# Scores of the first four head pairs taken in four array tiles from queries in place, with key decays of two pairs kept in PSUM

## The edit

For pairs 0 to 3 RM, its memset and ScalarE's copies into it are gone. Each score of a level from 1 on is made of 48 products of 64 rows, one for each head and chunk, whose moving operand is read from R in place (32 columns of the right halves); the scores of a level fill two banks, the same ones at every level. So TensorE waits for `update_r` of the level before and for the pick of the level before, and `update_r` waits for the scores of its level. For pairs 0 and 1 GpSimd makes the decays of levels 1 to 4 right behind `update_r` of level 0 and those of level 5 behind level 3; ScalarE copies the odd ones into PSUM (`keep_decays`, banks 4 to 7), and VectorE's `update_k` reads them there. `pick` runs over one more dimension. The transposes of pair 3 wait for the moves of pair 3, and ScalarE does these moves ahead of the copies of pair 2's transposed keys.

```diff
--- before.py
+++ after.py
@@ -126,9 +126,7 @@
         def blocks(buffer):
             return buffer[:, :].rearrange("p (c a m) -> p c a m", c=NCH, a=2)
 
-        cursor[0] = w2_at + BUNDLE
-        RM = sb("RM", [P, 2, 2, NCH, 2, C // 2])
-        assert cursor[0] <= region_f and BUNDLE <= 8 * KD * F1
+        assert w2_at + BUNDLE <= region_f and BUNDLE <= 8 * KD * F1
 
 
         cursor[0] = region_w
@@ -214,10 +212,10 @@
         s_r = [sem(f"s_r{q}") for q in range(NPAIR)]
         s_kw = [sem(f"s_kw{q}") for q in range(NPAIR)]
         s_v = [sem(f"s_v{q}") for q in range(NPAIR)]
-        s_rm0, s_rm = sem("s_rm0"), sem("s_rm")
+        s_rm = sem("s_rm")
         s_uk_dve, s_uk_act, s_ur, s_scores = sem("s_uk_dve"), sem("s_uk_act"), sem("s_ur"), sem("s_scores")
         s_upr, s_upk = sem("s_upr"), sem("s_upk")
-        s_wp_dve, s_wp_pool = sem("s_wp_dve"), sem("s_wp_pool")
+        s_wp_dve, s_wp_pool, s_kd = sem("s_wp_dve"), sem("s_wp_pool"), sem("s_kd")
         s_k = [sem("s_k0"), sem("s_k1")]
         s_picked, s_moved = sem("s_picked"), sem("s_moved")
         s_kt, s_ktsb, s_ktsb3 = sem("s_kt"), sem("s_ktsb"), sem("s_ktsb3")
@@ -285,7 +283,7 @@
 
         def copied(q, lev):
 
-            return 2 * counted(q, NLEV - 1, lev - 1)
+            return 2 * counted(q - LANES, NLEV - 1, lev - 1)
 
         def scores(q):
 
@@ -294,12 +292,14 @@
 
         def right_scores(q, lev):
 
-            at = 2 * (q % 2) + lev % 2 if q < LANES else q % 2
-            return PS[:, at, 0:NC * C].rearrange("p (a c n) -> p a c n", a=2, c=NC)
+            if q < LANES:
+                at = 2 * (q % 2)
+                return PS[:, at:at + 2, 0:NC * C // 2].rearrange("p a (c n) -> p a c n", c=NC)
+            return PS[:, q % 2, 0:NC * C].rearrange("p (a c n) -> p a c n", a=2, c=NC)
 
         def right_queries(q, lev):
 
-            return RM[:, q % 2, lev % 2, :, :, :] if q < LANES else blocks((UR, UK)[lev % 2][q])
+            return blocks((UR, UK)[lev % 2][q])
 
         def tail_bank(q, x):
 
@@ -320,6 +320,13 @@
                 return KW[q][:, 1, :]
             return WP[q][:, wbase(lev):wbase(lev) + (S >> lev)]
 
+        def key_decay(q, lev):
+
+            if lev == 1:
+                return PS[:, 4 + q, 0:S // 4]
+            at = (0, 0, 0, S >> 3, (S >> 3) + (S >> 4), (S >> 3) + (S >> 4) + (S >> 5))[lev]
+            return PS[:, 6 + q, at:at + (S >> (lev + 1))]
+
         def chunk_decay(q, k):
 
             at = wbase(NLEV) + k
@@ -333,6 +340,8 @@
 
             if q < 2 and lev == 0:
                 engine.wait_ge(s_wp_dve, q + 1)
+            elif q < 2:
+                engine.wait_ge(s_wp_pool, 4 * q + lev if lev < NLEV - 1 else 9 + q)
             else:
                 engine.wait_ge(s_wp_pool, step(q, lev) - 2)
 
@@ -502,7 +511,10 @@
                 else:
                     pool.wait_ge(s_upr, step(q, lev - 1))
                     wait_decays(pool, q, lev - 1)
-                    pool.wait_ge(s_rm, copied(q, lev))
+                    if q < LANES:
+                        pool.wait_ge(s_scores, step(q, lev))
+                    else:
+                        pool.wait_ge(s_rm, copied(q, lev))
                 right = split(R[q][:, :], length)[:, :, 1, :]
                 left_decay = decay_of(q, lev).rearrange("p (m two) -> p m two", two=2)[:, :, 0:1]
                 pool.tensor_tensor(right, right, left_decay.broadcast_to([P, S // length // 2, length]), ALU.mult
@@ -550,9 +562,16 @@
                 pool.tensor_tensor(RS[:, of_n], VE[:, of_n], NEGH[:, of_n], ALU.pow).then_inc(s_rs, 1)
 
 
-            for lev in range(NLEV):
+            for q in range(2):
+                update_r(q, 0)
+                for lev in range(1, NLEV - 1):
+                    decays(q, lev)
+            for lev in range(1, NLEV):
                 for q in range(2):
-                    level(q, lev)
+                    update_r(q, lev)
+                if lev == 3:
+                    for q in range(2):
+                        decays(q, NLEV - 1)
                 if lev == 4:
                     for q in range(2, 4):
                         decays(q, 0)
@@ -663,22 +682,21 @@
 
                 length = 1 << lev
                 act.wait_ge(s_upr, step(q, lev - 1))
-                if lev >= 3:
-                    act.wait_ge(s_scores, step(q, lev - 2))
-                elif q >= LANES:
-                    act.wait_ge(s_scores, step(q, 0))
-                elif q >= 2:
-                    act.wait_ge(s_scores, step(q - 2, lev + 2 + lev % 2 * 2))
-                if q < 2 and lev == 1:
-                    act.wait_ge(s_rm0, 1)
+                act.wait_ge(s_scores, step(q, lev - 2 if lev >= 3 else 0))
                 for a in range(2):
-                    rows = slice(HOLD * a, HOLD * (a + 1)) if q < LANES else slice(0, P)
-                    to = right_queries(q, lev)[rows, :, a, :].rearrange("p c (m l) -> p c m l", l=length)
-                    queries = R[q][rows, :].rearrange("p (c m two l) -> p c m two l", c=NCH, two=2, l=length)[:, :, :, 1, :]
-                    if q < LANES:
-                        act.copy(to, queries).then_inc(s_rm, 1)
-                    else:
-                        act.activation(to, queries, ACT.Copy, scale=UCOL[:, HP + a:HP + a + 1]).then_inc(s_rm, 1)
+                    to = right_queries(q, lev)[:, :, a, :].rearrange("p c (m l) -> p c m l", l=length)
+                    queries = R[q][:, :].rearrange("p (c m two l) -> p c m two l", c=NCH, two=2, l=length)[:, :, :, 1, :]
+                    act.activation(to, queries, ACT.Copy, scale=UCOL[:, HP + a:HP + a + 1]).then_inc(s_rm, 1)
+
+            def keep_decays(q, first):
+
+                wait_decays(act, q, 0 if first else NLEV - 2)
+                if first:
+                    act.copy(key_decay(q, 1), by_parity(decay_of(q, 1), 1)).then_inc(s_kd, 1)
+                else:
+                    at = wbase(2)
+                    n = (S >> 2) + (S >> 3) + (S >> 4) + (S >> 5)
+                    act.copy(PS[:, 6 + q, 0:n // 2], by_parity(WP[q][:, at:at + n], 1)).then_inc(s_kd, 1)
 
             def move(q):
 
@@ -835,27 +853,21 @@
 
             prepare(0)
             prepare(1)
-            for lev in range(1, NLEV):
+            for first in (True, False):
                 for q in range(2):
-                    right_blocks(q, lev)
-                if lev in (3, 4):
-                    prepare(lev - 1)
+                    keep_decays(q, first)
+            prepare(2)
+            prepare(3)
             move(0)
             move(1)
-
-            for lev in range(1, NLEV):
-                for q in range(2, 4):
-                    right_blocks(q, lev)
-                if lev == 1:
-                    store_kt(0)
-                    store_kt(1)
-                if lev == 2:
-                    first_state(0)
-                    first_state(1)
+            store_kt(0)
+            store_kt(1)
+            first_state(0)
+            first_state(1)
             store_y(0)
             move(2)
+            move(3)
             store_kt(2)
-            move(3)
             first_state(2)
             store_y(1)
             first_state(3)
@@ -960,7 +972,11 @@
                     dve.wait_ge(s_upk, step(q, lev - 1))
                     dve.wait_ge(s_scores, step(q, lev))
                 left = split(KW[q][:, 0, :], length)[:, :, 0, :]
-                right_decay = decay_of(q, lev).rearrange("p (m two) -> p m two", two=2)[:, :, 1:2]
+                if q < 2 and lev:
+                    dve.wait_ge(s_kd, q + 1 if lev == 1 else q + 3)
+                    right_decay = key_decay(q, lev).rearrange("p (m l) -> p m l", l=1)
+                else:
+                    right_decay = decay_of(q, lev).rearrange("p (m two) -> p m two", two=2)[:, :, 1:2]
                 dve.tensor_tensor(left, left, right_decay.broadcast_to([P, S // length // 2, length]), ALU.mult
                                   ).then_inc(s_upk, 1)
 
@@ -977,11 +993,10 @@
                 else:
                     dve.wait_ge(s_picked, picks(q, lev - 1))
                     cols = slice((1 + lev) * (C // 2), (2 + lev) * (C // 2))
-                    src = right_scores(q, lev).rearrange("p a c n -> p (a c) n")
-                    dve.copy_predicated(AT[q][:, :, :, :].rearrange("p a c (m two l) -> p (a c) m two l", two=2, l=length)[:, :, :, 1, :],
-                                        MASK[:, cols].bitcast(I32).rearrange("p (x m l) -> p x m l", x=1, l=length
-                                                                             ).broadcast_to([P, NCH, C // 2 // length, length]),
-                                        src).then_inc(s_picked, 1)
+                    dve.copy_predicated(AT[q][:, :, :, :].rearrange("p a c (m two l) -> p a c m two l", two=2, l=length)[:, :, :, :, 1, :],
+                                        MASK[:, cols].bitcast(I32).rearrange("p (x y m l) -> p x y m l", x=1, y=1, l=length
```

(16 more changed lines are left out.)

## The computation

```python
def _attn_ref(r, k, v, w, u):          # B, H, S, D = 2, 8, 768, 48
    state = np.zeros((B, H, D, D)); y = np.zeros_like(r)
    for t in range(S):
        kt, vt, rt, wt = k[:, :, t], v[:, :, t], r[:, :, t], w[:, :, t]
        cur = einsum('bhd,bhe->bhde', u[None] * kt, vt)
        y[:, :, t] = einsum('bhd,bhde->bhe', rt, state + cur)
        state = wt[:, :, :, None] * state + einsum('bhd,bhe->bhde', kt, vt)
    return y

def reference(...):
    x = attn_out as (B, S, H * D)
    X = fft over tokens, then over channels; u = x + real(X)      # 768 x 384
    x = u + relu(layernorm(u) @ w_ch1) @ w_ch2                    # hidden 1536
    h = gelu(x @ w_in); a, v = halves of h                        # 1024 -> 2 x 512
    return x + (a * (w_sg @ (layernorm(v) * g_ln) + b_sg)) @ w_out
```

## The kernel as it stood

| | |
|---|---|
| median of 3 runs | 430.04 us (429.86 to 434.77) |
| the profiled execution, span | 427.5 us |
| TensorE (PE) busy | 398.3 us, 93% |
| VectorE (DVE) busy | 261.2 us, 61% |
| ScalarE (ACT) busy | 169.4 us, 40% |
| GpSimd (POOL) busy | 150.4 us, 35% |
| chain that ended last | PE 85%, POOL 4%, issue 4%, DVE 3%, ACT 2%, DMA 2% |
| levels of pairs 0 and 1, then 2 and 3 | first score at 6.65 us, the last of pair 3 over at 52.72 us |
| first product of the transform stage | 64.78 us |

### Its profile

The page is one execution under the profiler, slowest core; times in us unless marked ns, Lnnn a source line. Parts: engine busy times, 40 slices in busy tenths (PEclk is TensorE's granted clock), DMA queues, the critical chain, the costliest instruction groups (busy, mean ns, idle before and its releaser), DMA issues.

```text
span 427.5 us, 10454 instructions
## 1 busy us (share of the span) xinstructions
PE 398.3 (93%) x4324; PEld 377.6 (88%) x4324; DVE 261.2 (61%) x523; ACT 169.4 (40%) x349; POOL 150.4 (35%) x165
## 2 busy tenths in 40 slices
PE   1758889999998999899999999999999999999997
PEld 1757778789997999899989999999899999899996
DVE  4969779889545575355734434114797763697762
ACT  3698446575223665122341112111565220565210
POOL 2989531979702543002000106672026010026000
PEclk9989989999999999999999999999999999999999
DMA  7991237654434000000051393540000003000002
GB/s 254 414 412 43 67 160 234 238 150 145 135 140 134 7 3 3 2 2 2 2 166 57 91 402 87 154 134 2 0 2 1 2 1 109 2 0 2 0 20 92
DMA packets 13080, 41.36 MB, mean 97 GB/s; under 512 B 1512, under 2 KB 5610, under 8 KB 12266
## 3 DMA queue, kind: packets, MB, share of 16 engines
q1 hardware_dynamic: 9648, 24.16, 17.4%
q0 software_dynamic: 1008, 13.01, 7.9%
q10 hardware_dynamic: 2378, 3.54, 2.4%
HBM read 37.16 MB, written 4.72 MB: 98 GB/s over the span
## 4 chain that ended last, share of the span: by engine, by line
PE 85%; POOL 4%; issue 4%; DVE 3%; ACT 2%; DMA 2%; SPq 0%; POOLq 0%; ACTq 0%; DVEq 0%
PE PS L1329 23%; PE PS L1331 22%; PE PS L1330 22%; PE PS L1357 5%; PE PS L1413 4%; POOL R L508 2%; POOL WP L493 2%; DMA R<-r_dram 2%; PE PS L1424 1%; PE PS L1391 1%; PE PS L1378 1%; PE PS L1530 1%; PE PS L1481 1%; PE PS L1523 1%; PE PS L1472 1%
## 5 line engine op out<-in xcount | busy, mean ns | idle before, releaser
L1151 DVE SCALAR_TENSOR_TENSOR HL<-PS,HH 128x384 fp32r<-128x384 f32 x48 | 26.7, 557 | 79.4 <-ACT HH L819 79.4
L819 ACT ACTIVATE HH<-PS 128x384 fp32r<-128x384 f32 x48 | 23.6, 491 | 93.9 <-PE PS L1331 93.7
L1329 PE MATMUL PS<-W2H,HH 128*128 128x384 f32 x144 | 49.9, 346 | 0.0
L1331 PE MATMUL PS<-W2H,HL 128*128 128x384 f32 x144 | 48.2, 335 | 0.0
L1330 PE MATMUL PS<-W2L,HH 128*128 128x384 f32 x144 | 48.2, 335 | 0.0
L1329 PE MATMUL PS<-UTH,W1H 128*128 128x384 f32 x138 | 47.6, 345 | 0.0
L1331 PE MATMUL PS<-UTH,W1L 128*128 128x384 f32 x138 | 46.2, 335 | 0.0
L1330 PE MATMUL PS<-UTL,W1H 128*128 128x384 f32 x138 | 46.1, 334 | 0.0
L508 POOL TENSOR_TENSOR R<-R,WP 128x384 f32<-128x384 f32 x40 | 38.9, 975 | 12.2 <-ACT UR L681 7.5
L964 DVE TENSOR_TENSOR KW<-KW,WP 128x384 f32<-128x384 f32 x40 | 31.2, 781 | 8.5 <-PE PS L1357 8.0
L1331 PE MATMUL PS<-SGH,ZL 128*128 128x384 f32 x96 | 32.1, 334 | 0.0
(11 more groups left out here) (164 smaller groups left out, 987.8 us busy)
## 6 DMA issues: line engine op xcount, KB each, us to landing
KW<-kw_dram SPq DMA_DIRECT2D x6, 768.0 KB, 7.2
RAW<-w_dram SPq DMA_DIRECT2D x12, 384.0 KB, 4.3
R<-r_dram SPq DMA_DIRECT2D x8, 384.0 KB, 6.7
V<-v_dram SPq DMA_DIRECT2D x8, 288.0 KB, 7.0
W1H<-w_dram POOLq DMA_DIRECT2D x1, 2304.0 KB, 9.8
W2H<-w_dram POOLq DMA_DIRECT2D x1, 2304.0 KB, 9.3
SGH<-w_sgt_dram POOLq DMA_DIRECT2D x1, 2304.0 KB, 12.2
RAW<-w_sgt_dram SPq DMA_DIRECT2D x6, 384.0 KB, 3.3
```

The costliest lines, as they stand in the source:

```text
L819: act.activation(HH[:, f % HSLOT, :], hidden_bank(n, f), ACT.Relu).then_inc(s_hh, 1)
L1151: dve.scalar_tensor_tensor(HL[:, f % HSLOT, :], hidden_bank(n, f), 0.0, HH[:, f % HSLOT, :].bitcast(F32), ALU.max, ALU.subtract).then_inc( ...
L1329: pe.matmul(dst, lh, rh, start=start, stop=False)
L1331: return pe.matmul(dst, ll, rh, start=False, stop=stop)
```

## Forecast, written ahead of the run

It took TensorE to bound the kernel after the first 64 us, so early gains move the rest forward: 4.5 - 0.5 (pair 3's transposes) - 0.3 (closer coupling) gives 3.7 us less, 426.3 us, 8 in 10 between 423.6 and 429.4.

## On the chip

Slower: a run takes 1.9% more time than it did.

The changed kernel took 439.37 us (median of 4 runs, 438.45 to 439.84) against 429.95 for the kernel before; the ratio is 1.0193, 95% interval 1.0141 to 1.0245, so it is 1.4 to 2.5% slower.

The account below looks back on a forecast made before the run.

Parts of the forecast that it names:

- Scores in 48 products should cost about what 24 do: Scores of a level: 48 products at 18 ns each, about 0.87 us, against 0.81 now, so no change.
- The 18 ns: Price of one score product, from 88 products of 48 columns on four tiles that took 1.60 us.
- the 12.2 us that the forecast gave the levels: Levels 1 to 5 of pairs 0 and 1: 3 us, 2.4 for each of levels 2 to 4, then 2; 16.7 before.
- update and pick: VectorE's loop in the levels of pairs 0 and 1: 0.54 + 0.56 us for each pair, hiding the other pair's scores.
- The forecast of 4 to 5 us: Gain in levels 1 to 5 of pairs 0 and 1: 12.2 us instead of 16.7.
- a pace of 2.4 us a level: Estimated time for each of levels 2 to 4 of pairs 0 and 1.
- The rival that was named: Levels: serial loop doesn't hide the other pair, four-tile scores take 1.5 us; stages grow some 3 us, 433; no chance of its own.
- the serial loop: The rival's chain in the levels: scores, update, pick, scores, not hiding the other pair.
- Pairs 2 and 3 and the tail: Stage of pairs 2 and 3 with the tail of 0 and 1: length kept within a microsecond; then about 0.5 us lost at pair 3's transposes.

## Looking back

### Why the prediction was wrong

It forecast 426.3 us, 3.7 faster, and the kernel took 439.4, 9.4 slower.

- **The step that failed: "Scores in 48 products should cost about what 24 do ... That is neutral."** It priced the array alone, by products of 48 columns that took 18 ns each in a later stretch. In the array the price was right: 96 such records took 1.60 us at the full clock. But a record comes with a weight load, and both are instructions that have to be fetched: the sum had no term for that. The main cause of the loss is that TensorE ran out of instructions in the stage with the doubled records: it stopped for 2.45 and 2.42 us in the middle of scores, 127 records apart, while the DMA engines were full (share 1.05) and brought two packets of instructions, 0.03 MB, in 9.2 us; it went on 1.48 and 1.33 us behind the end of a packet. Doubling the records of pairs 0 and 1 in the old kernel, with all its copies, waits and double buffers kept, made the same stops at the same counts and took 434.65 us, 5.5 more. The change with the old decays took 439.67 us, so the decays have no part in it that these runs show. The rest of the 9.4 us, from the doubled records of pairs 2 and 3 and the queries read in place, was not taken apart. With the transfers moved away from the levels of the changed kernel the stops in those of pairs 0 and 1 went, and the first score of pair 2 came at 28.7 us instead of 33.8; the kernel took 443.7 us all the same, because the moved loads met TensorE later, with a stop of 4.03 us.
- The Trainium skill, page "Runtime: NRT & Kernel Launch", section "Instruction fetch mechanics", says that instructions come in blocks of 16 KiB, 256 instructions, by a DMA queue of the engine's own. The trace agrees: 254 between two stops, and packets of 0.62 MB / 38 = 16 KB. It also says that crossing into a new block is mostly hidden; here it is not, because 127 records were used up in 2.2 to 4.1 us, and where TensorE stood for it a new block came after 4.0 to 4.3 us without data transfers and 6.6 us beside full ones.
- **The clock, the second part.** The 18 ns were taken from a stretch at the full clock, 2.4 GHz. In the levels of pairs 0 and 1 a record took 30 ns, which is the pace of the 1.2 GHz level (1.50 us for 48 also at 47.4 us, where the granted clock was 0.50), and that lasted to 37 us; the old kernel's records became fast at about 20 us. At 30 ns the 480 records of these levels are 14.4 us by themselves (an estimate from the two numbers), more than the 12.2 us that the forecast gave the levels. The stops alone are not what kept the clock low, since 384 records without a stop ran at the same slow pace once the transfers were away; unread products of 128 rows ahead of the first score did raise it. But it also fell again in a stop: with the unread products the scores took 0.90 us instead of 1.5, until TensorE stood for 2.35 us and the granted clock fell to 0.50 for 16 us, and that kernel took 439.8 us. What decides the clock is not settled. With unread products and quiet transfers together it stayed at 1.00 from 13 to 39 us, and pair 2 still began only at 29.2 us, with stops of about 1 us.
- **What was right.** The copies and decays left the levels: update and pick took 0.55 + 0.55 us, and GpSimd and ScalarE were not what TensorE waited for. With the transfers gone, pairs 0 and 1 were 1.8 us faster than in the old kernel, though at the lower clock. The forecast of 4 to 5 us needed a pace of 2.4 us a level, 96 records; even without data transfers at the full clock they came at 4.0 to 4.3 us for 127, so 3.1 us a level, and the shortest distance between two packets in any trace, 3.4 us, would give 2.6. No run reached the pace that was forecast over the levels.
- **The rival that was named**, a four-tile score that takes 1.5 us, was the measured size, and its sum of 433 us missed the stops; the serial loop that it blamed was not the cause: two sets of banks changed 439.67 to 439.32 us. The chance of two per cent that was given to slower by over 2% was far too small for a change that doubled the instructions of the busiest engine in the only stage where that engine wasn't sure to hide them.
- **Pairs 2 and 3 and the tail** were expected within a microsecond. They lost 3.0 and 2.4 us: stops of 1.14, 1.01 and 2.17 us, each ending 1.2 to 1.3 us behind a packet of instructions, the last beside the load of the MLP's weights, and in the levels a stretch of lower clock (granted 0.58 from 50 to 55 us), where 46 output records took 2.98 us, and 48 had taken 1.86. How much of that clock is owed to the stops is not settled: it was taken apart only for pairs 0 and 1.
- The decays made ahead and kept in PSUM, alone in the old kernel, took 429.15 us, a ratio of 0.997 (0.9925 to 1.0007): no loss, and no gain that these runs prove.

### What to carry to other kernels

Price a change on TensorE by its instructions as well as by its array time: where TensorE stood for instructions here, a new block of about 127 records came every 4 us without data transfers and after 6.6 us beside full ones, which is 32 to 52 ns a record whatever the array could do. A stop in the middle of a group of products, put down to "issue", with a fixed count of records from one to the next and an instruction packet that ended shortly before it did, is this; look then at the DMA share of that window. "Issue" alone is no proof: the old kernel's 2.12 us under that name ended at 28.28 us, right behind ScalarE's copy of the queries at 28.18, and no instruction packet had ended in the 2.4 us before. Moving loads out of the way moved the stop to where the loads went, and no such move brought a kernel with the doubled records under 440 us. The form with half as many records, each of 128 rows, is the faster one here.

### What the runs showed of the hardware

- TensorE's instructions share the DMA engines with the data: stops of 2.3 to 2.5 us at a DMA share of 1.05, of 4.0 and 4.4 us beside freshly issued loads of 3.5 MB, of 0.4 to 1.7 us with no data transfer at the full clock.
- They come in packets of 16,384 bytes, which took 0.9 to 1.8 us each in these traces. In all sixteen kernels their number is that of the records of products and weight loads divided by 256, rounded up (38 for 2 x 4804, 34 for 2 x 4324; TensorE's few semaphore instructions are left out). TensorE went on 1.2 to 1.6 us after the end of the one it stood for. Beside full transfers such a packet took no longer (1.1 us, against 1.0 to 1.4 without) but started later, 4.2 us after TensorE had gone on, against 1.2 to 1.9.
- The granted clock of the windows read 1.00 from 13 to 37 us in the changed kernel, and the records took 30 ns there, as at 0.5 to 0.6 later. In these traces the column says nothing of the clock until its first change; the pace of equal records does:

```profile
17.00:21.00 4.00, 3.89 (x140) 1.00 1.03 406
...
45.00:50.00 5.00, 3.48 (x117) 0.74 0.02 5
50.00:55.00 5.00, 4.94 (x171) 0.58 0.02 3
```

140 records in 3.89 us are 28 ns each at a granted clock of 1.00, and 171 in 4.94 us 29 ns each at 0.58.
